# Sequence transform on folded rows, first transforms of both halves ahead of the second ones

**Profile.** How to read it: one execution, slowest core, us unless ns; L and a number is a source line. 1 busy time by engine, 2 the same in 40 slices (tenths; PEclk the granted TensorE clock), 3 DMA queues, 4 the chain that set the end, 5 groups by cost and what they waited for, 6 DMA issues and landing times.

```text
span 1112.4 us, 17722 instructions
## 1 busy us (share of the span) xinstructions
PE 1089.9 (98%) x6100; PEld 948.8 (85%) x6100; DVE 393.1 (35%) x778; ACT 489.9 (44%) x1078; POOL 669.0 (60%) x597
## 2 busy tenths in 40 slices
PE   4999999999999999999999999999999999999998
PEld 3888887668999999899998996899999999999897
DVE  5898995345323222232232114233112121121211
ACT  5777775123443444344433433344434434444432
POOL 6578985433666666566665662465655665566564
PEclk9999999999999999999999999999999999999999
DMA  9769876801000000000000431000000000000000
GB/s 268 206 206 233 224 181 158 275 17 48 1 1 1 1 1 1 1 0 0 0 0 0 133 126 45 1 1 29 1 1 29 1 29 0 0 28 0 29 1 29
DMA packets 34219, 64.01 MB, mean 58 GB/s; under 512 B 3494, under 2 KB 12712, under 8 KB 34152
## 3 DMA queue, kind: packets, MB, share of 16 engines
q1 hardware_dynamic: 34072, 62.84, 19.8%
q10 hardware_dynamic: 80, 0.29, 0.1%
HBM read 44.25 MB, written 4.72 MB: 44 GB/s over the span
## 4 chain that ended last, share of the span: by engine, by line
PE 96%; DMA 2%; DVE 1%; SPq 1%; issue 0%; POOL 0%; ACT 0%; DVEq 0%; POOLq 0%
PE banks_ps L501 36%; PE banks_ps L515 36%; PE banks_ps L269 5%; PE banks_ps L400 4%; PE banks_ps L1144 4%; PE banks_ps L349 3%; PE banks_ps L1163 2%; PE banks_ps L639 2%; PE banks_ps L530 1%; DMA q_mask<-q_pair 1%; PE banks_ps L343 1%; PE banks_ps L1166 1%; PE banks_ps L421 1%; SPq L699 1%; PE banks_ps L1132 0%; DMA raw<-kq 0%
## 5 line engine op out<-in xcount | busy, mean ns | idle before, releaser
L555 POOL TENSOR_TENSOR w_lo<-w_raw,w_hi 128x512 fp32r<-128x512 f32 x192 | 248.8, 1296 | 266.5 <-ACT w_hi L551 266.5
L586 DVE SCALAR_TENSOR_TENSOR h_lo<-banks_ps,h_hi 128x384 fp32r<-128x384 f32 x192 | 107.0, 557 | 545.3 <-ACT h_hi L582 545.3
L564 POOL TENSOR_TENSOR w_lo<-w_raw,w_hi 128x512 fp32r<-128x512 f32 x192 | 247.4, 1289 | 42.5 <-ACT w_hi L560 41.2
L501 PE MATMUL banks_ps<-inT_hi,w_hi 128*128 128x384 f32 x768 | 260.6, 339 | 0.0
L501 PE MATMUL banks_ps<-inT_hi,w_lo 128*128 128x384 f32 x768 | 258.7, 337 | 0.0
L501 PE MATMUL banks_ps<-inT_lo,w_hi 128*128 128x384 f32 x768 | 257.8, 336 | 0.0
L515 PE MATMUL banks_ps<-w_hi,h_lo 128*128 128x512 f32 x576 | 227.8, 396 | 0.0
L515 PE MATMUL banks_ps<-w_lo,h_hi 128*128 128x512 f32 x576 | 227.4, 395 | 0.0
L515 PE MATMUL banks_ps<-w_hi,h_hi 128*128 128x512 f32 x576 | 224.9, 390 | 0.0
L582 ACT ACTIVATE h_hi<-banks_ps 128x384 fp32r<-128x384 f32 x192 | 94.5, 492 | 265.2 <-PE banks_ps L501 265.2
L560 ACT ACTIVATE w_hi<-w_raw 128x512 fp32r<-128x512 f32 x192 | 121.0, 630 | 155.5 <-PE banks_ps L515 155.5
(11 more groups left out here) (98 smaller groups left out, 1104.4 us busy)
## 6 DMA issues: line engine op xcount, KB each, us to landing
raw<-kq SPq DMA_DIRECT2D x32, 576.0 KB, 5.5
v_sb<-v_tiles SPq DMA_DIRECT2D x16, 320.0 KB, 5.8
k_mask<-k_pair SPq DMA_DIRECT2D x32, 144.0 KB, 4.3
q_mask<-q_pair SPq DMA_DIRECT2D x32, 144.0 KB, 5.0
w_raw<-w1a SPq DMA_DIRECT2D x16, 256.0 KB, 5.6
w_raw<-w2a SPq DMA_DIRECT2D x16, 256.0 KB, 5.7
w_raw<-w1b SPq DMA_DIRECT2D x16, 256.0 KB, 2.6
w_raw<-w2b SPq DMA_DIRECT2D x16, 256.0 KB, 2.9
```

The lines of the kernel that those rows point to most:

```text
L501: m = nc.tensor.matmul(hid_ps[r][:, 0:CN], a[:, r, kd, :], b[:, parity, kd, :], start=kd == 0 and b is inT_hi and a is w1_hi, stop=kd == K ...
L555: nc.gpsimd.tensor_tensor(w1_lo[:, slab % 2, :, :], w1_raw[:, slab, :, :], w1_hi[:, slab % 2, :, :].bitcast(F32), ALU.subtract).then_inc(w ...
L564: nc.gpsimd.tensor_tensor(w2_lo[:, slab % 2, :], w2_raw[:, slab, :], w2_hi[:, slab % 2, :].bitcast(F32), ALU.subtract).then_inc(w2_lo_done, 1)
L586: nc.vector.scalar_tensor_tensor(h_lo[:, slab % 2, :], hid_ps[slab % 2][:, 0:CN], 0.0, h_hi[:, slab % 2, :].bitcast(F32), ALU.max, ALU.sub ...
```

**Old kernel.**

| | before |
|---|---|
| measured, median of 3 | 1114.66 us |
| profiled execution | 1114.33 us, span 1112.4 us |
| TensorE busy | 1089.9 us, 98% of the span |
| GpSimd, ScalarE, VectorE busy | 669.0, 489.9, 393.1 us |
| chain that ended last | TensorE 96%, DMA 2%, VectorE 1% |
| granted clock of TensorE | 9 of 9 in all 40 slices |

**Computes.**

```python
# q, k, v: (4, 8, 576, 64); blocks of 64 tokens
scores = np.where(block_i >= block_j, scale * q @ k^T, -1e9)
x = softmax(scores) @ v                        # -> (4, 576, 512)

u = x + np.real(np.fft.fft(np.fft.fft(x, axis=1), axis=2))
un = (u - mean(u)) / np.sqrt(var(u) + 1e-6)
x = u + np.maximum(un @ w_ch1, 0) @ w_ch2      # w_ch1: (512, 2048)

u = x + ((x^T @ U) @ V)^T                      # U: (576, 32), V: (32, 576)
out = u + np.maximum(u @ w_ch1b, 0) @ w_ch2b
```

**Patch.** Cosines over the sequence repeat in mirrored order (token s and token 576 - s), so rows are now folded in pairs before the first transform: 289 rows in three tiles of 64, 128 and 97 in place of 576 in five. The host stores the tokens beyond the middle in reversed order within their blocks of 64; five SBUF-to-SBUF DMAs per batch bring the partner rows into fold_rev, and the fold adds or subtracts them. The first three batches are folded on GpSimd; of the last, VectorE folds the columns, and VectorE and GpSimd fold two column groups of rows each. Evictions of the first transform have three pieces in place of two. The first transforms of both halves run before the second transform of either, and the last pair's transposes follow the first frequency row of half 0. In attention the query operand is made first, the copy of the key operand by DMA is dropped, and later loads follow the first two copies. Flattening uses fewer, larger DMAs and comes at other places of the queue.

```diff
+def fold_rows(t):
+    return (HD, P, HALF - HD - P)[t]
+
...
+def token_order():
...
+    order = np.arange(S)
+    for c in range(4, S // HD):
+        a = max(HD * c, HALF)
+        order[a:HD * c + HD] = order[a:HD * c + HD][::-1].copy()
+    return order
...
-    seq = np.zeros((2, P, NT, HALF), np.float32)
-    for t in range(NT):
-        rows, a = tile_rows(t), tile_start(t)
+    seq = np.zeros((2, P, FT, HALF), np.float32)
+    for t in range(FT):
+        rows, a = fold_rows(t), tile_start(t)
         seq[0, :rows, t] = np.cos(ang[a:a + rows])
         seq[1, :rows, t] = np.sin(ang[a:a + rows])
...
-            dve.wait_ge(rounded, 2 * (2 * p + h) + 1)
-            nc.vector.scalar_tensor_tensor(k_pair[0:HD, o, :], raw[0:HD, o, 0, :], SCALE,
-                                           k_pair[0:HD, o, :].bitcast(F32), ALU.mult, ALU.subtract
+            dve.wait_ge(rounded, 2 * (2 * p + h) + 2)
+            nc.vector.scalar_tensor_tensor(k_low[0:HD, o, :], raw[0:HD, o, 0, :], SCALE,
+                                           k_high[0:HD, o, :].bitcast(F32), ALU.mult, ALU.subtract
                                            ).then_inc(low_keys[h], 1)
...
-        FOLD_PARTS = (NT + 1) // 2
-        FOLD_STEPS = 4 * FOLD_PARTS + 2
+        FOLD_LEVEL = 8
+        FOLD_STEPS = FOLD_LEVEL + 7
+        FOLD_SLOTS = 7
         FOLD_FROM = 13
-        XF_DMAS = [16 * n for n in (9, 14, 23, 28)]
-
+        REVERSE_DMAS = 5
+
+        def fold_end(b):
+            return FOLD_STEPS * B - FOLD_LEVEL - 2 if b == B - 1 else FOLD_STEPS * (b + 1)
+
+
...
+        def fold_columns(engine, semaphore, b, n):
+            x = x_raw[:, b % 2, :, :, :].rearrange("p t q c -> p q t c")
+            mid = fold_mid[:, :, :, :].rearrange("p t q c -> p q t c")
+            if n == 0:
+                engine.tensor_tensor(mid[:, 0:4:3, :, 0], x[:, 0:2, :, 0], x[:, 2:4, :, 0], ALU.add
+                                     ).then_inc(semaphore, 1)
+                engine.tensor_tensor(mid[:, 1:3, :, 0], x[:, 0:2, :, 0], x[:, 2:4, :, 0], ALU.subtract
+                                     ).then_inc(semaphore, 1)
+            tiles = (slice(3, 5), slice(1, 3), slice(0, 1))[n]
+            low, high = x[:, 0:2, tiles, 1:P], x[:, 3:1:-1, tiles, P - 1:0:-1]
+            engine.tensor_tensor(mid[:, 2:4, tiles, 1:P], low, high, ALU.subtract).then_inc(semaphore, 1)
+            engine.tensor_tensor(mid[:, 0:2, tiles, 1:P], low, high, ALU.add).then_inc(semaphore, 1)
+        XF_DMAS = [16 * n for n in (3, 5, 8, 10)]
+
+
+        UPPER = HD * 5
+
+        def upper_blocks(a):
...
+
+        def reverse_pairs(queue):
...
+
+        def reverse_low_rows(queue):
+            queue.dma_start(fold_rev[1:HD, 2, :, :], fold_mid[HD:P - 1, 4, :, :]).then_inc(reversed_in, 16)
+
...
+            queue.dma_start(fold_rev[HD + 1:P, 1, :, :], fold_mid[HD:P - 1, 3, :, :]).then_inc(reversed_in, 16)
+            queue.dma_start(fold_rev[HD + 1:fold_rows(2) - 1, 0, :, :], fold_mid[fold_rows(2):P, 2, :, :]
...
+
+
+        def fold_half(engine, queue, semaphore, half):
+            q = 2 * half
...
+            att = x_att[:, PPB * (B - 1) + q:PPB * (B - 1) + q + 2, :, :]
+            queue.wait_ge(reversed_in, 16 * REVERSE_DMAS * B)
...
+            engine.tensor_tensor(mid[:, :, :, 1:P], mid[:, :, :, 1:P], rev[:, :, :, 1:P], op).then_inc(semaphore, 1)
...
+                engine.tensor_tensor(att[:, 0:1, :, 0], mid[:, 0:1, :, 0], rev[:, 0:1, :, 0], ALU.subtract
+                                     ).then_inc(semaphore, 1)
+                engine.tensor_tensor(att[:, 1:2, :, 0], mid[:, 1:2, :, 0], rev[:, 1:2, :, 0], ALU.add
+                                     ).then_inc(semaphore, 1)
+                queue.wait_ge(semaphore, FOLD_STEPS * (B - 1) + 3)
+            else:
+                engine.tensor_tensor(att[:, :, :, 0], mid[:, :, :, 0], rev[:, :, :, 0], ALU.add).then_inc(semaphore, 1)
+                queue.wait_ge(semaphore, FOLD_LEVEL + 2)
+            low, high = mid[:, 0, :, 1:P], mid[:, 1, :, P - 1:0:-1]
+            engine.tensor_tensor(att[:, 0, :, 1:P], low, high, ALU.add).then_inc(semaphore, 1)
+            engine.tensor_tensor(att[:, 1, :, 1:P], low, high, ALU.subtract).then_inc(semaphore, 1)
 
         def chunk_loop(eng, chunk):
...
                     o = u % SLOTS
                     sp.wait_ge(rounded, 2 * u + 1)
-                    sp.dma_start(k_mask[0:HD, o, :].bitcast(F32), k_pair[HD:P, o, :].bitcast(F32)
-                                 ).then_inc(high_copied[o], 16)
-                    sp.wait_ge(rounded, 2 * u + 2)
                     sp.dma_start(q_mask[0:HD, o, :].bitcast(F32), q_pair[0:HD, o, :].bitcast(F32)
                                  ).then_inc(high_copied[o], 16)
 
...
                     def move_rows(rows, tiles, src_rows, src_tiles):
-                        for n in range(tiles.stop - tiles.start):
-                            sp.dma_start(
-                                x_flat[rows, f + tiles.start + n, :].rearrange("p (q c) -> p q c", q=PPB),
-                                x_raw[src_rows, b % 2, :, src_tiles.start + n, :]
-                            ).then_inc(xf_in, 16)
+                        sp.dma_start(x_flat[rows, f + tiles.start:f + tiles.stop, :],
+                                     x_raw[src_rows, b % 2, src_tiles, :, :].rearrange("p t q c -> p t (q c)")
+                                     ).then_inc(xf_in, 16)
...
+                def reverse(b):
+                    if b == 0:
+                        sp.wait_ge(cleared, 1)
+                    if b == B - 1:
+                        sp.wait_ge(folded_last, FOLD_LEVEL)
+                    else:
+                        sp.wait_ge(folded, FOLD_STEPS * b + FOLD_LEVEL)
+                    reverse_pairs(sp)
+                    reverse_low_rows(sp)
+                    if b < B - 1:
+                        reverse_rest(sp)
...
                 load_head(0)
                 load_head(1)
-                load_head(2)
-                load_values(0)
-                load_head(3)
-                load_values(1)
                 for u in range(UNITS):
                     copy_high(u)
+                    if u == 1:
+                        load_head(2)
+                        load_values(0)
+                        load_head(3)
+                        load_values(1)
...
-                    if b > 0 and n == 0:
+                    if b > 0 and n == 2:
                         flatten(b - 1)
+                    b, n = divmod(u - FOLD_FROM, 2 * PPB)
+                    if b >= 0 and n == 2:
+                        reverse(b)
...
+                for half in range(2):
+                    after(sp, pv_done[half], PAIRS - 3)
+                load_values(PAIRS - 1)
                 sp.dma_start(cos_seq[:, :, :], seq_tab[0]).then_inc(tables_in, 16)
                 sp.dma_start(sin_seq[:, :, :], seq_tab[1]).then_inc(tables_in, 16)
-                for p in range(PAIRS - 1, PAIRS):
-                    for half in range(2):
-                        after(sp, pv_done[half], p - 2)
-                    load_values(p)
                 flatten(B - 2)
-                flatten(B - 1)
...
-                for j in range(4):
-                    load_w2(j)
                 sp.dma_start(model[:, :, :], model_tab).then_inc(small_tables, 16)
                 sp.dma_start(nyquist[:, :], nyq_tab).then_inc(small_tables, 16)
                 sp.dma_start(batch_sel[:, :], sel_tab).then_inc(small_tables, 16)
+                reverse(B - 1)
+                flatten(B - 1)
+                for j in range(4):
+                    load_w2(j)
                 sp.wait_ge(xf_in, XF_DMAS[B - 1])
-                sp.wait_ge(folded, FOLD_STEPS * B)
+                sp.wait_ge(folded, fold_end(B - 1))
                 for j in range(4, SLABS):
                     load_w1(j)
                     load_w2(j)
...
                                             q_pair[HD:P, o, :].bitcast(F32), ALU.subtract).then_inc(low_queries, 1)
                     pool.wait_ge(low_queries, u + 1)
 
-
-
                 def fold(b, n):
                     q = PPB * b
-                    if n == 2 * FOLD_PARTS:
-                        low, high = x_raw[:, b % 2, 0:2, :, 0], x_raw[:, b % 2, 2:4, :, 0]
-                        nc.gpsimd.tensor_tensor(x_att[:, q + 1:q + 3, :, 0], low, high, ALU.subtract
-                                                ).then_inc(folded, 1)
-                        nc.gpsimd.tensor_tensor(x_att[:, q:q + 4:3, :, 0], low, high, ALU.add).then_inc(folded, 1)
-                        return
...
+                        nc.gpsimd.tensor_tensor(lower[:, 0:2, :, 1:P], lower[:, 0:2, :, 1:P], upper[:, 0:2, :, 1:P],
+                                                ALU.add).then_inc(folded, 1)
+                    elif n == 4:
+                        nc.gpsimd.tensor_tensor(lower[:, 2:4, :, 1:P], lower[:, 2:4, :, 1:P], upper[:, 2:4, :, 1:P],
```

(160 more changed lines are left out.)

81 lines of the change are left out of this document (54 added, 27 removed).

**After the run.** Change in run time: +2.2%.

The changed kernel takes 1139.87 us (median of 4 runs, 1136.59 to 1142.70), the kernel before 1115.13 us: slower, ratio 1.022 with a 95% interval of 1.0186 to 1.0254 (clear of noise, but 2% lies inside the interval). The profiled execution took 1138.01 us.

A forecast was written before the change was run, and what follows sets the result against it. TensorE was taken to set the pace nearly everywhere. Savings of 20.2 + 1.3 + 1.9 + 4, less 2 us for wait and statistics, gave 25.4 us: 1114.66 becomes 1089.3 us, range 1085 to 1095 us.

The forecast's parts named there:

- half 0's first transform was to cover almost all of the last batch's fold: Before half 1's first transform: 13.6 us of TensorE work hides the last fold, leaving 1.5 us of wait.
- the columns: In the last batch's fold: VectorE's share, folding columns, takes about 4 us.
- the row folds: In the last batch's fold: the row folds shared by VectorE and GpSimd take about 4 us.
- Two fifths of the first transform's 50.6 us were to go: Between attention and first MLP: five tiles become three with the same columns, so 20.2 us leave the path.
- The transfers that bring the partner rows in reverse: In the last batch's fold: the row-reversing transfers take 3 to 5 us.
- The frequency row of half 0: After attention: the row fills the wait for the last normalization instead of following it, saving about 1.9 us.
- Gaps ahead of the second transforms: Before each second transform (215.98 to 216.62 us): gaps vanish with both first transforms ahead, saving 1.3 us.
- Statistics moved into the second transform: In the second transform: moving statistics there costs 0.5 us.
- The start: At kernel start: the first q_mask transfer goes ahead of later loads and one GpSimd operation sooner, saving 4 us.
- attention to stay bound by TensorE: In attention beyond the start: TensorE still sets the pace; no further saving or loss was counted.
- The strongest way to slower: Last batch's transfers queue behind flattening and tables; TensorE waits over 26 us for the fold, 1117 us; slower had chance 0.02.

**Why the prediction was wrong.**

The forecast was 1089.3 us, 25.4 us saved; the kernel became 24.7 us slower. **The main cause: TensorE ran at half clock for 78 us, from 211.1 to 289.6 us, which cost about 35 us.** From the end of its wait for the last batch's fold to the MLP it took 79.61 us (213.83 to 293.44); the same work takes 16.47 us for half 1's first transform at full clock (in the run with that wait filled by matmuls) and 28.37 us for the two second transforms (13.52 and 14.85 us in the kernel before). 79.61 - 16.47 - 28.37 = 34.8 us, 14.5 of them in the first transform and 20.3 in the second transforms.

**The step that failed: half 0's first transform was to cover almost all of the last batch's fold, with 1.5 us of wait allowed, and the wait was counted at its own length, with nothing for the clock.** The wait was 4.45 us: the columns took 3.3 us (4 were allowed), the transfers with their issuing 9.3 us (3 to 5), the row folds 5.5 us (4). With that wait filled by matmuls, 5.6 us of extra work, the clock stayed at 2.4 GHz through both first transforms and the kernel took 1118.45 us in one run, 21 us less. So the wait is what lowered the clock. The Trainium skill (TensorE: Matmul & The Clock Gate, section "HAM oscillation — how this bites in real kernels") tells of matmuls that wait for DMAs and start again at half clock; on the fall the trace agrees, with 0.50 granted after 4.45 us.

**What made a short fall a long one: in the first transform, the folded tiles of different heights.** A wait of 4.28 us put into the kernel before, with its five tiles, lowered the clock for only 3.4 us (it was back 3.7 us after TensorE resumed), and that kernel took 1120.33 us. With the folded tiles of 64, 128 and 97 rows the clock did not return in the whole first transform, neither here nor in the two traces where it fell with the loads held back or with the old order of the halves. With all three tiles over 128 rows, and the wait as long as 5.66 us, it returned after 3.5 us, and the kernel took 1114.56 us, 25 us less than the changed one. With 96 rows in each, nearly the same number in all (part of the sum is left out there), it returned after 10.0 us. So the number of rows alone does not explain it: with that number, tiles of one height won the clock back and mixed ones did not. That the change of height does it is the likeliest reading, from one run each, and not fully shown: the rows have some part too (10.0 us against 3.5), and low tiles of one height were not tried. What the trace shows at such a change is a matmul that follows late (changed kernel, first transform of half 0; line, operation, shapes, count, busy us, mean ns):

```profile
L1261 PE MATMUL banks_ps<-cos_seq,x_att 128*128 128x289 f32 x8 | 3.0, 459 | 0.0
L1261 PE MATMUL banks_ps<-cos_seq,x_att 64*128 64x289 f32 x8 | 3.0, 454 | 0.0
L1261 PE MATMUL banks_ps<-cos_seq,x_att 97*128 97x289 f32 x8 | 2.6, 406 | 0.0
```

and the weight loads ahead of them (with their idle time, and what ended it):

```profile
L1261 PEld LDWEIGHTS banks_ps<-cos_seq,x_att 97*128 97x128 f32 x8 | 1.5, 191 | 0.4
L1261 PEld LDWEIGHTS banks_ps<-cos_seq,x_att 128*128 128x128 f32 x8 | 1.2, 188 | 1.5 <-issue 1.5
L1261 PEld LDWEIGHTS banks_ps<-cos_seq,x_att 64*128 64x128 f32 x8 | 1.2, 184 | 1.4 <-issue 1.4
```

Where the height stays (the runs with 128 rows in every tile) or falls from 128 to 97, the load runs beside the matmul before and a matmul takes 406 ns; after a change between 64 and another height it waits and the matmul takes some 50 ns longer. The changed kernel pays this at two tiles of three; the kernel before, by its tiles of 64 rows and four times 128, at two of five. The busy share of TensorE shows none of it: it stands at 1.00 per us at either clock. Why such gaps should hold the clock down was not measured.

**In the second transforms the clock stayed down as well.** In the changed kernel they began at half clock and won it back only after 45 us. In the runs with the wait filled, with 128 rows and with 96 rows, the clock fell anew in the second transform, after gaps of 0.34 or 0.35 us, and stayed down until the MLP had begun, some 27 us. In the kernel before, with a wait of 4.12 us put in front of half 1's second transform, it was back after 12.9 us. Why it differs stays open.

**The other terms.**
- Two fifths of the first transform's 50.6 us were to go: the mechanism is right, the size was off. Per matmul record the mixed tiles take 309 ns and not 283 (14.83 us for 48, against 22.63 for 80), so about 2.5 us less was saved. With 128 rows in every tile it is 244 ns.
- The transfers that bring the partner rows in reverse were to take 3 to 5 us: the last one alone takes 7.96 us. It is not mainly contention: with the loads behind it held back it still took 6.73 us, the idle was 3.2 us and the kernel 1142.19 us.
- The frequency row of half 0 (the single row that goes ahead of its first transform) was to fill the wait for the last normalization and save 1.9 us: the mechanism is right, and the number is near by luck. The idle ahead of the row was 1.14 us; the row also fills 0.61 us ahead of the last pair's transposes, 1.75 us in all:

```profile
188.80 0.63 PE L421 MATMUL banks_ps<-ident,out_t 128*128 128x128 f32 x4 [0.61 <-DVE out_t L966]
190.67 2.69 PE L1132 MATMUL banks_ps<-cos_seq,x_att 64*2 64x289 f32 x10 [1.14 <-DVE x_raw L453]
```

From the last attention values to the first transform it takes 2.34 us and not 5.14; 1.05 us of that is the shorter row.
- Gaps ahead of the second transforms (215.98 to 216.62 us, and the like in the other half) were to give 1.3 us: there were none. A list of the longest pieces of the chain leaves out the short ones that fill this time with TensorE's work:

```profile
215.99 0.22 PE banks_ps L1163 x2
216.21 0.41 PE banks_ps L1166 x2
216.62 1.09 PE banks_ps L1163 x8
```

- Statistics moved into the second transform were to cost 0.5 us. At half clock TensorE does not wait for them; at full clock, in the run with the wait filled, it does, and that fall of the clock for 27 us comes right behind. With the statistics moved out, the clock stood at 2.4 GHz past that place.
- The start was to save 4 us, and attention to stay bound by TensorE: wrong. The first pair's rows leave at 31.44 us in place of 31.63, because the second pair's operands, now loaded later, land only at 13.84 us. Then attention loses 4 us: its values end at 192.22 us and not 188.21. The waits of the changed kernel show where (who waited for what: us in total, times, longest):

```profile
POOL x_att L908 <- DMA fold_rev<-fold_mid: 20.9, 3, 9.6
```

GpSimd, which also makes the operands of the next heads, stands still until the reversed rows land, 5.35 us for the first batch, and the chain from 73 to 152 us runs through GpSimd and these transfers. This was read from the traces and not tried by itself.

The strongest way to slower was named as TensorE waiting over 26 us for the fold. It waited 4.45 us, and the clock did the rest. Summed up, between forecast (-25.4 us) and traces (+23.8 us in the span) lie 49.2 us: 34.8 us of half clock, 8 us in start and attention, 3 us more wait, 2.5 us of slower matmuls and 1.3 us of gaps that were none, less the 0.5 us for the statistics, 49.1 us.

The order of the halves alone is not the cause: with the old order, and the folded rows kept, the kernel took 1135.4 us, and the clock fell after an idle of 1.33 us. What remains open: whether the second transforms of the changed kernel would hold the clock with no wait at all. With the first wait filled and the statistics moved, GpSimd's weight split between the halves made TensorE wait 3.5 us, the clock fell there, and the kernel took 1115.68 us (0.9985 to 1.0020 of the kernel before).

**What to carry to other kernels.**

Before a change makes TensorE wait in a stage where it had been busy throughout, price the wait with what may follow it: look up in a trace whether the work behind it brings the clock back, and read the granted clock stretch by stretch ahead of any busy share. When a contraction is cut into tiles, try them at one height, with zeros in the table for the rest: full tiles took a fifth less time per matmul here, and the clock came back. When an operation is inserted into an engine that feeds the next stage's operands, its waits are part of that stage's path, even if its busy time fits. And before time between two rows of a chain is called a gap, look at the engine's timeline there.

**What the runs showed of the hardware.**

- The clock fell after idles of 1.33 to 5.66 us, and in three runs after gaps of no more than 0.35 us in the second transform; in the profiled run of the kernel before, whose waits in this stage are 1.1 us and less, it did not fall. So the length of the idle alone does not decide it.
- What brought it back differed: 3.7 us of five-tile first transform, 3.5 us of full 128-row tiles, 4.6 and 10.0 us of 96-row tiles (two waits of one run), and not at all in 31 us of tiles of 64, 128 and 97 rows. The second transform with transposes took 12.9 us in the kernel before, and had not done it after 25 us in three runs with folded rows.
- A matmul of 289 columns takes 406 ns in the records where its weights could be loaded beside the one before, and about 455 ns at a change between 64 rows and another height; spaced in time, 244 ns per record with one height and 309 with three.
- Five transfers within SBUF of 4 to 256 KB, 574 KB in all, landed 5.5 to 8 us after the last was issued, although 576 KB in one transfer from HBM took 4.29 us. With the loads held back the last still took 6.73 us, while all queues together moved 4 to 27 GB/s in its last 4 us.
- While VectorE and GpSimd folded rows side by side, GpSimd's 762-element operation took 2.50 us, where those of the earlier batches took 1.80 to 2.22, and a VectorE addition of 6 elements took 1.76 us, where one of 10 elements, with GpSimd idle, took 0.18.
